# Values loaded once and spread on the chip, both heads in one operation, identity products moved from the router's end to later waits

### Which function is being tuned?

```python
# attention: batch 4, 8 heads, 768 tokens, head_dim 64, 8 memory rows
for c in range(nc):                       # 24 chunks of 32 queries
    k_ctx = k[:, :, l_start:r_end]        # 16 rows to the left, the chunk, 8 to the right
    k_full = concatenate([mem_k, k_ctx]); v_full = concatenate([mem_v, v_ctx])
    scores = scale * q_c @ k_full.T
    a = exp(scores - max(scores)); a = a / (sum(a) + 1e-9)
    out[chunk] = a @ v_full
# x: 3072 tokens x 512; experts: 8, four slots each
logits = x @ phi
d = softmax over tokens; slot_input = d.T @ x
slot_out[e] = relu(slot_input[e] @ w1[e]) @ w2[e]          # 512 -> 1024 -> 512
x = softmax over slots(logits) @ slot_out
# last network, 512 -> 2048 -> 512
r = relu(x @ w_in); y = (s * r * r + b) @ w_out
```

### Which lines change?

The values come as 32 own rows and 8 memory rows of each head, with one extra chunk of columns; GpSimd copies the 24 rows that a window shares with the next chunk to their place, one operation a head. The scores of a chunk lie in the order of rows, memory, next rows and the window of values in the order of rows, next rows, memory, so the subtraction reorders them in four operations. The maximum, the exponential, and the three steps of the division each take both heads in one operation; the whole exponential of the next unit stands ahead of the copies of the transposed output (`xT_copy`) on ScalarE, where half of it stood behind them. Products with the identity, whose results nothing reads, become fewer in the router's end and are added in the expert stage, in the wait for `w_in` and ahead of the last network.

```diff
-                sp.dma_start(v_win[:, n % NV], v[n]).then_inc(v_loaded[n % NV], 16)
+                for a in range(2):
+                    sp.dma_start(v_win[a * WIN:a * WIN + CHUNK, n % NV], v[n, a, 0:CHUNK]).then_inc(v_loaded[n % NV], 16)
+                for a in range(2):
+                    sp.dma_start(v_win[(a + 1) * WIN - MEM:(a + 1) * WIN, n % NV, 0:NCH * VC], v[n, a, CHUNK:CHUNK + MEM, 0:NCH * VC]
+                                 ).then_inc(v_loaded[n % NV], 16)
...
+            for n in range(UNITS):
+                pool.wait_ge(v_loaded[n % NV], 64 * (n // NV) + 64)
+                for a in range(2):
+                    if n or a:
+                        pool.wait_ge(v_spread, 2 * n + a)
+                    nc.gpsimd.tensor_copy(v_win[a * WIN + CHUNK:a * WIN + CHUNK + NEXT, n % NV, 0:NCH * VC],
+                                          v_win[a * WIN:a * WIN + NEXT, n % NV, VC:(NCH + 1) * VC]
+                                          ).then_inc(v_spread, 1)
...
-            def exps(n, a):
-                act.wait_ge(shifted, 2 * n + a + 1)
-                part = prob[:, :, a * WIN:(a + 1) * WIN]
-                nc.scalar.activation(part, part, ACT.Exp, scale=SCALE).then_inc(probs_ready, 1)
+            def exps(n):
+                act.wait_ge(shifted, 4 * n + 4)
+                nc.scalar.activation(prob[:], prob[:], ACT.Exp, scale=SCALE).then_inc(probs_ready, 2)
...
                 if n + 1 < UNITS:
-                    exps(n + 1, 0)
+                    exps(n + 1)
                 if n >= 1:
                     xT_copy(n - 1, 0)
                 if 1 <= n < UNITS:
                     xT_copy(n - 1, 1)
-                if n + 1 < UNITS:
-                    exps(n + 1, 1)
...
-                sv = bank[SB[a]][:, 0:NT * WIN].rearrange("p (t c) -> p t c", c=WIN)
+                steps = pair[SB[0] // 2][:, :, 0:2 * NT * STEP].rearrange("p a (t k c) -> p a t k c", k=2, c=STEP)
+                sv = pair[SB[0] // 2][:, :, 0:2 * NT * STEP].rearrange("p a (t c) -> p a t c", c=2 * STEP)[:, :, :, 0:WIN]
                 dve.wait_ge(scores_made, 2 * n + 2)
-                nc.vector.tensor_reduce(smax[:, a], sv, X, ALU.max).then_inc(max_ready, 1)
-                dve.wait_ge(max_ready, 2 * n + a + 1)
-                nc.vector.tensor_tensor(prob[:, :, a * WIN:(a + 1) * WIN], sv,
-                                        smax[:, a].unsqueeze(2).to_broadcast([P, NT, WIN]), ALU.subtract
-                                        ).then_inc(shifted, 1)
+                nc.vector.tensor_reduce(smax[:], sv, X, ALU.max).then_inc(max_ready, 1)
+                dve.wait_ge(max_ready, n + 1)
+                for a in range(2):
+                    lanes = prob[:, :, a * WIN:(a + 1) * WIN].rearrange("p t (k c) -> p t k c", k=2)
+                    low = smax[:, a].unsqueeze(2).unsqueeze(3)
+                    nc.vector.tensor_tensor(lanes[:, :, :, 0:NEXT], steps[:, a, :, :, 0:NEXT],
+                                            low.to_broadcast([P, NT, 2, NEXT]), ALU.subtract).then_inc(shifted, 1)
+                    nc.vector.tensor_tensor(lanes[:, :, :, NEXT:CHUNK],
+                                            steps[:, a, :, 0, NEXT:STEP].rearrange("p t (k c) -> p t k c", k=2),
+                                            low.to_broadcast([P, NT, 2, MEM]), ALU.subtract).then_inc(shifted, 1)
...
-                x_transposes(n - 1, 1, (v_loaded[0], 16 * m + 16))
+                x_transposes(n - 1, 1, (v_spread, 4 * m + 2))
...
-            idle(SB[1], 8)
+            idle(SB[1], 4)
             x_transposes(UNITS - 1, 1, None)
-            idle(SB[1], 3)
+            idle(SB[1], 2)
             router_logits(UNITS - 1, B - 1, HP - 1)
-            idle(SB[1], 4)
+            idle(SB[1], 2)
...
-            idle(SB[1], 2)
+            idle(SB[1], 1)
             router_tokens(B - 1)
...
+                if i == EXP // 2 - 1:
+                    idle(1, 8)
                 down(i)
                 down_transposes(i - 1)
...
+            idle(3, 3)
             pe.wait_ge(eoutT_ready, EXP // 2)
             for f in range(FK):
+                if f > 0:
+                    idle(3, 6)
                 pe.wait_ge(wi_loaded[f], 16)
...
+            idle(7, 16)
             pe.wait_ge(wh_lo, 2)
             pe.wait_ge(comb_lo, 2 * B + 2)
             hidden(0, 0, 0)
             hidden(1, 0, 1)
+            idle(7, 14)
             last_layer(0, True, False)
```

More of the change, by code:

```diff
@@ L22, in build @@
     BAND = LEFT + CHUNK + RIGHT
-    WIN = v.shape[1] // 2
-    MEM = WIN - BAND
-    NCH = v.shape[2] // (D + 1)
+    MEM = v.shape[2] - CHUNK
+    WIN = BAND + MEM
+    NCH = v.shape[3] // (D + 1) - 1
+    NEXT = WIN - CHUNK - MEM
     S = NCH * CHUNK
@@ L53, in build @@
     assert FK == HP and B == EXP // 2 and WIN == 64 and 2 * D == P and SLOTS * 4 == P and NF == 2 and NT == 6
-    assert GTOK == 2 * P and v.shape[2] == NCH * VC and QK == S + NCH * STEP + WIN - STEP
+    assert GTOK == 2 * P and NEXT == 24 and QK == S + NCH * STEP + WIN - STEP
     out_t = out.rearrange("(n t p) c -> n t p c", t=TT, p=P)
@@ L107, in build @@
     a[0] = max(a[0], region + 4 * SLOT // 2)
-    v_win = sb("v_win", [P, NV, NCH * VC], base=a)
+    v_win = sb("v_win", [P, NV, (NCH + 1) * VC], base=a)
     prob = sb("prob", [P, NT, P], base=a)
@@ L165, in build @@
     with ctx:
-        bank = [ctx.enter_context(nc.psum_tensor(f"bank{i}", [P, 512], F32)) for i in range(8)]
+        pair = [ctx.enter_context(nc.psum_tensor(f"pair{i}", [P, 2, 512], F32)) for i in range(4)]
+        bank = [pair[i // 2][:, i % 2] for i in range(8)]
         def sem(name):
@@ L173, in build @@
         qk_loaded = [sem(f"qk_loaded{i}") for i in range(NQ)]
-        v_loaded = [sem(f"v_loaded{i}") for i in range(NV)]
+        v_loaded, v_spread = [sem(f"v_loaded{i}") for i in range(NV)], sem("v_spread")
         scores_made, max_ready = sem("scores_made"), sem("max_ready")
@@ L299, in _ @@
             pool.wait_ge(ident_ready, 4 + NF + GROUPS)
+            for n in range(UNITS):
[6 more added lines that the diff above has]
+                                          ).then_inc(v_spread, 1)
+            pool.wait_ge(v_spread, 2 * UNITS)
             nc.gpsimd.memset(slotT[:], 0.0).then_inc(slotT_cleared, 1)
@@ L351, in _ @@
             act.wait_ge(stats_set, 2)
-            exps(0, 0)
-            exps(0, 1)
+            exps(0)
             for n in range(UNITS + 1):
@@ L432, in _, with softmax @@
         def _(dve):
-            def softmax(n, a):
-                sv = bank[SB[a]][:, 0:NT * WIN].rearrange("p (t c) -> p t c", c=WIN)
+            def softmax(n):
+                steps = pair[SB[0] // 2][:, :, 0:2 * NT * STEP].rearrange("p a (t k c) -> p a t k c", k=2, c=STEP)
+                sv = pair[SB[0] // 2][:, :, 0:2 * NT * STEP].rearrange("p a (t c) -> p a t c", c=2 * STEP)[:, :, :, 0:WIN]
                 dve.wait_ge(scores_made, 2 * n + 2)
-                nc.vector.tensor_reduce(smax[:, a], sv, X, ALU.max).then_inc(max_ready, 1)
-                dve.wait_ge(max_ready, 2 * n + a + 1)
-                nc.vector.tensor_tensor(prob[:, :, a * WIN:(a + 1) * WIN], sv,
-                                        smax[:, a].unsqueeze(2).to_broadcast([P, NT, WIN]), ALU.subtract
-                                        ).then_inc(shifted, 1)
@@ L443, in normalise @@
-            def normalise(n, a):
-                ov = bank[OB[a]][:, 0:NT * VC].rearrange("p (t c) -> p t c", c=VC)
+                nc.vector.tensor_reduce(smax[:], sv, X, ALU.max).then_inc(max_ready, 1)
[8 more added lines that the diff above has]
+                                            low.to_broadcast([P, NT, 2, MEM]), ALU.subtract).then_inc(shifted, 1)
@@ L446, in normalise @@
+            def normalise(n):
+                ov = pair[OB[0] // 2][:, :, 0:NT * VC].rearrange("p a (t c) -> p a t c", c=VC)
                 dve.wait_ge(attn_made, 2 * n + 2)
-                if a == 0 and n >= 1:
+                if n >= 1:
                     dve.wait_ge(xt_made, 2 * n)
-                if a == 0 and n >= 2:
+                if n >= 2:
                     dve.wait_ge(x_kept, n - 1)
-                nc.vector.tensor_scalar(osum[:, a].unsqueeze(2), ov[:, :, D:VC], EPS, None, ALU.add
-                                        ).then_inc(osum_ready, 1)
@@ L453, in normalise @@
[L453 to L458, removed]
+                nc.vector.tensor_scalar(osum[:], ov[:, :, :, D], EPS, None, ALU.add).then_inc(osum_ready, 1)
@@ L460, in router_stats @@
+                dve.wait_ge(osum_ready, 2 * n + 1)
+                nc.vector.reciprocal(orec[:], osum[:]).then_inc(osum_ready, 1)
+                dve.wait_ge(osum_ready, 2 * n + 2)
+                nc.vector.tensor_tensor(own(n).rearrange("p t (a c) -> p a t c", a=2), ov[:, :, :, 0:D],
+                                        orec[:].unsqueeze(3).to_broadcast([P, 2, NT, D]), ALU.mult
+                                        ).then_inc(x_ready, 2)
```

(19 more changed lines are left out.)

### Where does the old version spend its time?

The page is one execution under the profiler, slowest core; times in us unless marked ns, Lnnn a source line. Parts: engine busy times, 40 slices in busy tenths (PEclk is TensorE's granted clock), DMA queues, the critical chain, the costliest instruction groups (busy, mean ns, idle before and its releaser), DMA issues.

```text
span 476.4 us, 12214 instructions
## 1 busy us (share of the span) xinstructions
PE 432.9 (91%) x5151; PEld 324.0 (68%) x5151; DVE 261.7 (55%) x502; ACT 199.6 (42%) x365; POOL 2.8 (1%) x14
## 2 busy tenths in 40 slices
PE   2687788878999859999799999999999999999996
PEld 2555565656633327888588888888888888888885
DVE  2367777867521058886644464446444644464443
ACT  2256464646221137555334444444444444444441
POOL 2000000000000000000000000000000000000000
PEclk9899999999999887999999999999999999999999
DMA  7889999999889990000200020002000200020002
GB/s 290 310 335 418 419 417 418 419 420 429 354 329 422 422 410 6 2 1 1 89 0 1 0 89 0 0 0 88 0 0 0 88 0 0 0 87 2 0 1 88
DMA packets 13508, 75.71 MB, mean 159 GB/s; under 512 B 2224, under 2 KB 2224, under 8 KB 9392
## 3 DMA queue, kind: packets, MB, share of 16 engines
q1 hardware_dynamic: 13488, 75.44, 39.1%
HBM read 69.14 MB, written 6.29 MB: 158 GB/s over the span
## 4 chain that ended last, share of the span: by engine, by line
PE 79%; DMA 12%; DVE 4%; issue 3%; ACT 2%; SPq 0%; DVEq 0%; ACTq 0%
PE bank L961 19%; PE bank L962 19%; PE bank L963 19%; DMA v_win<-in_v 7%; PE bank L952 5%; DMA ring<-in_w_in 4%; PE bank L886 3%; PE bank L726 3%; PE bank L709 2%; PE bank L740 2%; PE bank L718 2%; PE bank L910 2%; PE bank L834 1%; DMA qkT<-in_qk 1%; PE bank L771 1%
## 5 line engine op out<-in xcount | busy, mean ns | idle before, releaser
L961 PE MATMUL bank<-wo_hi,g_hi 128*128 128x512 f32 x384 | 152.4, 397 | 3.3 <-DVE y_out L664 2.5
L962 PE MATMUL bank<-wo_lo,g_hi 128*128 128x512 f32 x384 | 151.8, 395 | 0.0
L963 PE MATMUL bank<-wo_hi,g_lo 128*128 128x512 f32 x384 | 150.7, 393 | 0.0
L648 DVE TENSOR_TENSOR sqr<-relu 128x512 f32<-128x512 f32 x96 | 66.4, 692 | 107.6 <-ACT relu L408 107.3
L408 ACT ACTIVATE relu<-bank 128x512 f32<-128x512 f32 x96 | 57.4, 598 | 159.2 <-PE bank L952 155.4
L961 PEld LDWEIGHTS bank<-wo_hi,g_hi 128*128 128x128 f32 x384 | 72.6, 189 | 21.5 <-DVE y_out L664 3.2
L963 PEld LDWEIGHTS bank<-wo_hi,g_lo 128*128 128x128 f32 x384 | 72.7, 189 | 16.7
L962 PEld LDWEIGHTS bank<-wo_lo,g_hi 128*128 128x128 f32 x384 | 72.7, 189 | 16.2
L652 DVE TENSOR_TENSOR g_lo<-sqr,g_hi 128x512 fp32r<-128x512 f32 x96 | 66.6, 693 | 4.1
L411 ACT ACTIVATE g_hi<-relu 128x512 fp32r<-128x512 f32 x96 | 61.0, 635 | 3.1
L952 PE MATMUL bank<-comb,wh 128*128 (+1 forms) x96 | 39.3, 412 | 2.7 <-DVE wh L631 2.5
(11 more groups left out here) (110 smaller groups left out, 300.3 us busy)
## 6 DMA issues: line engine op xcount, KB each, us to landing
ring<-in_w SPq DMA_DIRECT2D x16, 1024.0 KB, 10.9
qkT<-in_qk SPq DMA_DIRECT2D x16, 876.0 KB, 8.6
v_win<-in_v SPq DMA_DIRECT2D x16, 780.0 KB, 10.7
ring<-in_w SPq DMA_DIRECT2D x5, 2048.0 KB, 13.5
w_first<-in_w SPq DMA_DIRECT2D x3, 2048.0 KB, 13.3
out<-y_out SPq DMA_DIRECT2D x24, 256.0 KB, 2.1
ring<-in_w_out SPq DMA_DIRECT2D x4, 1024.0 KB, 19.9
ring<-in_w_in SPq DMA_DIRECT2D x4, 1024.0 KB, 14.8
```

The lines of the kernel that those rows point to most:

```text
L648: nc.vector.tensor_tensor(sqr[:, f % 2], relu[:, f % 2], relu[:, f % 2], ALU.mult).then_inc(sqr_ready, 1)
L961: nc.tensor.matmul(bank[t][:], g_hi[:, f % 4, cols], wo_hi[:, f], start=(f == 0), stop=False)
L962: nc.tensor.matmul(bank[t][:], g_hi[:, f % 4, cols], wo_lo[:, f], start=False, stop=False)
L963: last = nc.tensor.matmul(bank[t][:], g_lo[:, f % 4, cols], wo_hi[:, f], start=False, stop=(f == KF - 1))
```

### What were the times without the change?

| what | value |
| --- | --- |
| time, median of 3 runs | 478.07 us (477.84 to 479.7) |
| the profiled execution | 478.18 us |
| its span | 476.4 us |
| TensorE (matmul), VectorE, ScalarE, GpSimd busy | 432.9, 261.7, 199.6, 2.8 us |
| values loaded, each of 16 units | 780 KB, 10.7 us from issue to landing |
| queries and keys, each of 16 units | 876 KB |
| experts' first weights, with each unit | 1024 KB |
| pieces of one unit in the chain of waits, from 28.09 us | transposes of probabilities 0.87, scores 1.12, maximum 0.57, subtraction 0.57, exponential 0.52, two copies of the transposed output 0.77, router logits 0.63 |
| that unit, from the first transposes to the next unit's | 28.09 to 33.25 us |
| first expert product in the chain of waits | 128.69 to 132.26 us |
| `w_in` asked for, and its last part landed | 155.12 and 172.98 us |

### What happened to the run time?

Change in run time: +7.8%.

The changed kernel takes 515.92 us (median of 4 runs, 514.35 to 522.87) against 478.88 us before: a ratio of 1.0779, interval 1.0741 to 1.0817, so 7.8% slower. Slower was forecast, but at 482 us with a range that ended at 488; the loss is nine times the one forecast. The profiled execution is the longest of the four, 522.87 us with a span of 521.1 us; 512.6 to 515.6 us are the spans of the others, so its trace is read for where the time goes, not for the last per cent.

What follows compares the result with a forecast made beforehand. DMA bound attention before; after the change a loop of TensorE, VectorE and ScalarE, about 6.5 us a unit, was to bound it. Sum: 478 + 8 (attention with its start) - 1.5 (router's end) - 2.5 (clock) = 482 us, range 473 to 488.

Steps and rivals of the forecast that it cites:

- If DMA stayed the limit, four units would take 23.6 us.: Attention: about 270 KB less of a unit's 2,680 KB would bring four units from 26.26 to about 23.6 us; thought unlikely.
- GpSimd's copies should hide behind the loads.: Attention: GpSimd's copies of value rows were expected to be hidden behind the loads; no time was added for them.
- A unit becomes one loop of about 6.5 us.: Attention: transposes, scores, maximum, subtractions, exponential, copies and logits in turn, 6.5 us a unit against 5.16; four units 28.4.
- Fewer identity products give back 1.5 us, the clock 2.5.: Router's end: fewer identity products save about 1.5 us; last network: full clock saves about 2.5 us on its first dozen matmuls.
- After attention the end follows the first expert product.: After attention: DMA engines carry the remaining weights without a gap, so the end follows the first expert product; no separate term.
- The other side: Attention rival: loop overlaps more, four units take 25.5 us, about 3 us gained, time 471 us; faster by over 0.5%: 0.25.

### Why was the prediction wrong, and where it was right?

**Main cause.** The changed kernel is 37 us slower because its loads are slow, although they are smaller. In the profiled executions the first expert product after attention ended 40.7 us later than in the kernel before (172.96 and 132.26 us), of 44.7 us in all. The values of each unit (two heads of one batch) are written by two transfers into 32 neighbouring partitions and two into 8, instead of one into all 128. A 6,500-byte row then takes 485 ns, where a 6,240-byte row took 242, and the DMA engines, busy all the time in both kernels, move about 250 GB/s instead of 417. The same transfers, equal in number, bytes and order, took 255 ns a row when they went to every fourth and every twelfth partition, and the kernel took 498.4 us instead of 515.9. That run changed the partitions of all four transfers at once. With the values loaded whole in one transfer, and GpSimd's copies gone with the split, the kernel took 491.8 us.

The Trainium skill, page "SBUF — State Buffer", section "Door 1: The DMA port swizzle", says that a transfer's speed depends on how many of 16 ports its partitions reach: 32 neighbouring ones reach eight, and its table gives them 189 GB/s at 1 MiB against 328 for all 128. This case's trace agrees with the mechanism: the row's time halves, 485 to 255 ns, when only the partitions change. The ports themselves appear in no trace here.

**"If DMA stayed the limit, four units would take 23.6 us."** This step failed. It took the bytes that are left and divided them by the rate of the kernel before, 417 GB/s. That rate had been measured on transfers over all 128 partitions. Four units took 40.0 us (37.7 with the same loads and the exponential in halves). The loads were thereby ruled out as the limit, in favour of a loop of the engines, and they were the limit: the time from issue to landing of a unit's values in the chain of waits rose from about 11 us to between 11 and 14.4 us, from the second such wait on, for two thirds of the bytes, with 3 us of GpSimd's copies behind it. Slower was the right direction, but for another reason than the one given.

**Leaving out the smallest transfers was enough.** Without the two 8-row transfers, 100 KB of some 2.4 MB a unit, the kernel took 494.1 us, nearly all that any mending of the loads gave back, though the 32-row transfers were still slow (400 ns a row). The engines' loop was the limit by then, and the 32-row transfers weren't mended alone, so the two kinds can't be weighed against each other. What they cost isn't their own time but that of the other loads: rows of 8,192 bytes took 425 ns in the changed kernel, 320 before, and 322 without those transfers. It is lost beside the rows of values: in the changed kernel the rows of 8,192 bytes took 317 ns with no row of values under way, 501 beside a row of a 32-row transfer, 614 beside rows of both kinds; without the 8-row transfers they took 342 beside a row of a 32-row transfer. The page "DMA: Bandwidth & Descriptors" of the Trainium skill, section "Why a DMA increments its semaphore by 16 and not by 1", gives a rule by which a transfer of 8 rows is split over 8 of the 16 DMA engines. That would put half of the engines behind the other half. But the same 8 rows, sent to every twelfth partition, left the rows of 8,192 bytes at 315 ns, so such a split alone isn't enough; the records here don't name the engine of a packet, and how the other loads are slowed stays open.

**"GpSimd's copies should hide behind the loads."** They didn't: two of 1.5 us in a row stand in the chain of every second unit of the changed kernel, each time behind the landing, 6 of the 40.0 us of four units. With the same transfers sent to every fourth and twelfth partition, copies still in place, no copy stood in the chain of waits, so the copies count only behind late loads. The slow loads without the copies weren't run.

**"A unit becomes one loop of about 6.5 us."** The step said that with the whole exponential ahead of the copies of the transposed output the three engines wait for one another in turn, unit by unit. Right to within 0.02 us, and hidden. With the same transfers sent to every fourth and twelfth partition the loads were no longer the limit, and a unit took 6.48 us in the chain, of maximum 0.97, subtractions 1.16, exponential 0.84, copies 0.77, logits 0.63, transposes 0.82 and scores 1.12. The subtractions had been put 0.09 us too long and the 0.17 us between the pieces left out, so the closeness of the sum is in part luck. With whole windows in one transfer four units took 28.2 us at full clock and 30.2 with the clock at half for a part, against 28.4 predicted. There, doing the exponential in halves again, the second behind the copies of the transposed output, took the kernel from 491.8 to 481.7 us. In the changed kernel itself the same edit gave 1 us (514.9 for 515.9): the slower of loop and loads sets the pace, they don't add up. Eight of the 37 us were forecast from a loop that never got to rule.

**"Fewer identity products give back 1.5 us, the clock 2.5."** The mechanism held in part, the sum didn't. Alone on the kernel before, the moved products gave 479.0 us for 478.6, a ratio of 1.0023 (0.9988 to 1.0058). The granted clock was at full speed ahead of the last network, where it had been at half, and the first products there took 0.23 us for 0.43. The router's end gave 0.9 us of the 1.5: from the first of its identity products to the first expert product it took 10.9 us, 11.8 before. And the step left out the products themselves: 16 took 3.8 us and 14 took 3.1, and the stretch from the last product with `w_in` to the first with `w_out` grew from 5.4 to 7.6 us.

**"After attention the end follows the first expert product."** The loads did, TensorE didn't. With the moved products alone, the last part of `w_in` landed 40.6 us behind the end of the first expert product (40.7 before), but the products with the identity were still running, and the product with that part ended 43.8 us behind it, 41.9 before (173.62 - 129.86 and 174.14 - 132.26). In the changed kernel it was 46.5 us: the landing came 1.2 us later than before, and the product began 3.6 us after the landing. These 4.6 us stood in no term of the sum.

**The other side.** The forecast was 482 us, range 473 to 488, and the one rival worked out was faster: a loop that overlaps more and a time of 471 us. The loop overlaps no more than was counted. The range failed on the slow side, for which no rival was named.

**What is left.** With the values loaded whole in one transfer and the exponential in halves, 481.7 us remain against 478. By the trace it lies behind attention: the first expert product ended 0.5 us later than before, and the last product with `w_in` 45.5 us after it, where it was 41.9 before and 43.8 with the identity products moved alone. TensorE was still at identity products when the last part landed, 3.6 us before its product began, and the granted clock was at half from 167.7 to 171.1 us, where the kernel with the identity products moved alone had it at full speed. The loads' saving of bytes wasn't tried together with spread partitions and the short loop.

### What carries over to other kernels?

Bytes saved in a load can be priced at the kernel's DMA rate only if the partitions stay as spread as those the rate was measured on; read packet times by size and GB/s beside the busy share, for "fully busy" may mean stalled. A few rows into a few neighbouring partitions can slow the other loads in flight; here leaving them out, spreading the partitions and loading whole windows in one transfer each undid it. When one limit is lifted, the next loop in order (here TensorE, VectorE, ScalarE) can be added up piece by piece from the chain of waits, but the lifted limit has to be measured first; and filler products for the clock need to be counted at their own length against the wait that they fill.

### What did the runs show of the hardware that was not expected?

- DMA engines with a busy share of 1.02 moved 236 GB/s in one stretch and 417 in the kernel before: the share counts the time in which packets are under way, not what they move.
- VectorE was held up by GpSimd's copies, in one operation. An operation on 6 values a partition took 172 ns before and 1,339 ns once in the changed kernel; it ended 0.03 us after GpSimd's copies did (108.24 + 3.03 = 111.27). GpSimd's and VectorE's timelines of the changed kernel:

```profile
108.24 3.03 POOL L311 COPY v_win<-v_win 24x1560 f32<-24x1560 f32 x2 [6.94 <-DMA v_win<-in_v]
```

```profile
109.96 1.34 DVE L522 TENSOR_SCALAR rowden<-rowsum 128x6 f32<-128x6 f32 x1
```

  The Trainium skill, "SBUF — State Buffer", section "SBUF: two separate sides", tells of a port pair that some of VectorE's operations share with GpSimd, and that whichever starts first holds for a whole instruction; the 1,339 ns agree with it. It is 1.2 us, in one of four batches, and not the cause of the loss. With the values sent to every fourth and twelfth partition the same operation took 1.28 us once, and the `comb` operation behind it 2.06 us, where 0.96 is usual.
- With attention set by the loop of three engines, the granted clock fell from 2.4 GHz to 1.2 and back, 0.86 of full speed on average from 60 to 84 us with whole windows loaded, where it was 1.00 in the kernel before. TensorE had stood idle for 0.5 and 1.5 us between 62.9 and 65.4 us; the clock was at half from 66.1 to 69.6, and the scores in that time took 1.57 us instead of 1.11. It fell once more from 79.8 to 83.2 us. Of the 30.2 us that this batch took, where the next one took 28.2 at full clock, that is about 2 us.
